# Attention stage: sums of squares and gate products of later batches on GpSimd, all block carries on VectorE, the last keys' product in halves

## What was changed

- Batches 1 to 3: GpSimd adds the squares (`magnitude`), with the floor for the logarithm now added as a bias on ScalarE. ScalarE also makes the factor's linear part in one more pass (into `t0`); VectorE makes the factor `u0`; GpSimd multiplies both gates by it.
- VectorE makes the block carries of all four batches; GpSimd made those of batches 1 and 2.
- GpSimd joins the segments of batches 1 and 2 as before, now between the sum and the gate products of the batch after.
- The negated imaginary gate (`minus`) moves on ScalarE from chunk 1 to chunk 4.
- The last batch's keys are divided and multiplied in two halves, and TensorE starts to turn the first half when it is ready.

```diff
 # GpSimd
+            def magnitude(b, par):
+                u0, u1, u2 = gate_parts(par)
+                pool.wait_ge(squares_ready, b + 1)
+                T.tensor_tensor(u0, u0, u1, ALU.add).then_inc(sum_ready, 1)
+
+            def make_gates(b, par):
+                u0, u1, u2 = gate_parts(par)
+                pool.wait_ge(factor_ready, b)
+                T.tensor_tensor(u1, are[:, :, :], u0, ALU.mult)
+                T.tensor_tensor(u2, aim[:, :, :], u0, ALU.mult).then_inc(unit_ready, 1)
+
             def step(i, par, follow, scan_follows):
                 chain.restart()
-                if follow and CARRY_IN[i + 1] == "gpsimd":
-                    carry_in(pool, T, chain, i + 1, 1 - par)
                 if scan_follows:
-                    join(i + 2, par)
+                    magnitude(i + 2, par)
+                if follow:
+                    join(i + 1, 1 - par)
+                if scan_follows:
+                    make_gates(i + 2, par)
 
             join(0, 0)
-            join(1, 1)
+            magnitude(1, 1)
+            make_gates(1, 1)
             batches(step)
 # ScalarE
-                chain.link(nc.scalar.activation(u1, u0, ACT.Ln))
+                if half is None:
+                    chain.link(nc.scalar.activation(u1, u0, ACT.Ln, bias=consts["tiny"][:, 0:1]))
+                else:
+                    chain.link(nc.scalar.activation(u1, u0, ACT.Ln))
                 chain.link(nc.scalar.activation(u1, u1, ACT.Exp, scale=-0.5, bias=consts["log_max"][:, 0:1]))
+                if half is None:
+                    nc.scalar.activation(t0, u1, ACT.Identity, scale=-EPS / MAG_MAX, bias=consts["unity"][:, 0:1])
                 nc.scalar.activation(u2, u1, ACT.Square, scale=1.0 / MAG_MAX).then_inc(done(rsqrt_ready, half), 1)
...
-                    if scan_follows and c == 1:
-                        minus(i + 2, par)
                     if follow and c == 3:
                         norm_squares(i + 1, 1 - par)
+                    if scan_follows and c == 4:
+                        minus(i + 2, par)
 # VectorE
-                chain.link(V.tensor_scalar(u2, u1, -EPS / MAG_MAX, 1.0, ALU.mult, ALU.add))
-                chain.link(V.scalar_tensor_tensor(u0, u1, 1.0, u2, ALU.min, ALU.mult))
+                if half is None:
+                    V.scalar_tensor_tensor(u0, u1, 1.0, t0, ALU.min, ALU.mult).then_inc(factor_ready, 1)
...
+            def make_k_in_halves(b, par):
+                factor = are[:, :, :]
+                dve.wait_ge(norm_inverse_ready, b + 1)
+                chain.link(V.tensor_tensor(factor, t0, t1, ALU.mult))
+                dve.wait_ge(k_loaded, (b + 1) * 16)
+                for half in range(2):
+                    part = span(half)
+                    chain.link(V.scalar_tensor_tensor(factor[:, part, :], factor[:, part, :], 2.0, t1[:, part, :],
+                                                      ALU.subtract, ALU.mult))
+                    chain.link(V.tensor_tensor(kin[:, part, :], factor[:, part, :], kin[:, part, :], ALU.mult))
+                    V.tensor_tensor(tilde[:, 0, part, :, :], kin[:, part, :].unsqueeze(2).broadcast_to([P, J // 2, 2, D]),
+                                    unit[:, par, part, 1:3, :], ALU.mult).then_inc(done(k_ready, half), 1)
...
-                if scan_follows:
-                    magnitude(i + 2, par)
                 mask(i, 0)
                 mask(i, 1)
                 if follow and i > 0 and JOIN_SEGMENTS[i + 1] == "vector":
                     join_segments(dve, V, chain, i + 1, 1 - par)
                 if scan_follows:
                     rsqrt(i + 2, par)
+                    scale(i + 2, par)
                 mask(i, 2)
...
-                if scan_follows:
-                    scale(i + 2, par)
-                    make_gates(i + 2, par)
                 mask(i, 3)
                 split_weights(1)
                 if follow:
-                    if CARRY_IN[i + 1] == "vector":
-                        carry_in(dve, V, chain, i + 1, 1 - par)
+                    carry_in(dve, V, chain, i + 1, 1 - par)
                     apply_carry(i + 1, 1 - par)
...
-                if follow:
+                if scan_follows:
                     make_k(i + 1, 1 - par)
+                elif follow:
+                    make_k_in_halves(i + 1, 1 - par)
...
             scan(dve, V, chain, 0, 0, 1, JB)
             join_blocks(dve, V, chain, 0, 0)
-            magnitude(1, 1)
             dve.wait_ge(one_ready, 2)
             join_segments(dve, V, chain, 0, 0)
             rsqrt(1, 1)
+            scale(1, 1)
             carry_in(dve, V, chain, 0, 0)
             apply_carry(0, 0)
             make_q(0, 0)
-            scale(1, 1)
-            make_gates(1, 1)
             norm(0)
 # TensorE
                     if g == NG:
+                        pe.wait_ge(*((k_ready, b + 1) if b < B - 1 else (done(k_ready, 0), 1)))
+                    if g == NG + NG // 2:
                         pe.wait_ge(k_ready, b + 1)
```

More of the change, by code:

```diff
@@ L30, in _constants @@
     log_max = sb("log_max", [P, 1])
+    unity = sb("unity", [P, 1])
+    tiny = sb("tiny", [P, 1])
     in_range = sb("in_range", [P, 48])
@@ L42, in _ @@
             nc.gpsimd.memset(log_max[:, :], LOG_MAX)
+            nc.gpsimd.memset(unity[:, :], 1.0)
+            nc.gpsimd.memset(tiny[:, :], TINY)
             nc.gpsimd.memset(in_range[:, :], 1.0)
@@ L51, in _ @@
                                     base=0, pattern=[[1, P]], channel_multiplier=-1).then_inc(ready, 1)
-    return dict(ident=ident, causal=causal, eps=eps, q_one=q_one, log_max=log_max,
+    return dict(ident=ident, causal=causal, eps=eps, q_one=q_one, log_max=log_max, unity=unity, tiny=tiny,
                 in_range=in_range, bad=bad, ready=ready, count=2, bad_ready=bad_ready)
@@ L390, in _attention_phase @@
         rsqrt_ready = sem("rsqrt_ready")
+        factor_ready = sem("factor_ready")
         unit_ready = sem("unit_ready")
@@ L427, in _attention_phase @@
         range_summed = sem("range_summed")
-        early = {s: sem(f"early_{n}") for n, s in dict(a_loaded=a_loaded, squares_ready=squares_ready, sum_ready=sum_ready,
+        early = {s: sem(f"early_{n}") for n, s in dict(a_loaded=a_loaded, k_ready=k_ready, squares_ready=squares_ready, sum_ready=sum_ready,
                                                        rsqrt_ready=rsqrt_ready, unit_ready=unit_ready).items()}
@@ L458, in _attention_phase @@
         JOIN_SEGMENTS = ("vector", "gpsimd", "gpsimd", "vector")
-        CARRY_IN = ("vector", "gpsimd", "gpsimd", "vector")
         SPARE = HH * C2
@@ L792, in scale @@
                 u0, u1, u2 = gate_parts(par, half)
-                chain.link(V.tensor_scalar(u2, u1, -EPS / MAG_MAX, 1.0, ALU.mult, ALU.add))
-                chain.link(V.scalar_tensor_tensor(u0, u1, 1.0, u2, ALU.min, ALU.mult))
+                if half is None:
+                    V.scalar_tensor_tensor(u0, u1, 1.0, t0, ALU.min, ALU.mult).then_inc(factor_ready, 1)
+                else:
+                    chain.link(V.tensor_scalar(u2, u1, -EPS / MAG_MAX, 1.0, ALU.mult, ALU.add))
+                    chain.link(V.scalar_tensor_tensor(u0, u1, 1.0, u2, ALU.min, ALU.mult))
             def make_gates(b, par, half=None):
```

## The computation

```python
def _attn_ref(q, k, v, a_re, a_im):          # B, H, S, D = 4, 8, 768, 48
    mag = np.sqrt(a_re * a_re + a_im * a_im)
    scale = np.minimum(mag, 0.999) / (mag + 1e-06)
    a_re_n, a_im_n = (a_re * scale, a_im * scale)
    ...
    for t in range(S):
        ar, ai = (a_re_n[:, :, t, :, None], a_im_n[:, :, t, :, None])
        new_re = ar * S_re - ai * S_im
        new_im = ar * S_im + ai * S_re
        kv = np.einsum('bhd,bhe->bhde', k[:, :, t], v[:, :, t])
        S_re, S_im = (new_re + kv, new_im)
        y[:, :, t] = np.einsum('bhd,bhde->bhe', q[:, :, t], S_re)
```

## Where the time went without the edit

| | |
|---|---|
| median of 3 runs | 887.76 us (885.87 to 887.98) |
| the profiled execution, its span | 884.22 us, 882.4 us |
| VectorE (DVE) busy, whole span | 705.1 us |
| ScalarE (ACT) busy | 552.9 us |
| GpSimd (POOL) busy | 319.4 us |
| TensorE (PE) busy | 672.7 us |

### Profiler output for the unedited kernel

The page is one execution under the profiler, slowest core; times in us unless marked ns, Lnnn a source line. Parts: engine busy times, 40 slices in busy tenths (PEclk is TensorE's granted clock), DMA queues, the critical chain, the costliest instruction groups (busy, mean ns, idle before and its releaser), DMA issues. The chain is left out here.

```text
span 882.4 us, 11988 instructions
## 1 busy us (share of the span) xinstructions
PE 672.7 (76%) x4130; PEld 606.4 (69%) x4131; DVE 705.1 (80%) x999; ACT 552.9 (63%) x860; POOL 319.4 (36%) x312
## 2 busy tenths in 40 slices
PE   0027358775857595697899999999999999999960
PEld 0017358664856594696699889889788888888850
DVE  3999997899899978564778798888788878888750
ACT  5151455365536334664889878978787987987830
POOL 0000006100720000001566557657556755765722
PEclk9999975868877898698999999999999999999995
DMA  8230410341005112452001100010100100010002
GB/s 267 107 144 1 161 54 10 134 108 71 19 19 126 55 27 58 167 198 74 1 1 36 37 1 12 26 37 1 37 36 0 36 36 0 0 36 2 0 36 77
DMA packets 50543, 49.58 MB, mean 56 GB/s; under 512 B 29744, under 2 KB 45104, under 8 KB 47920
## 3 DMA queue, kind: packets, MB, share of 16 engines
q1 hardware_dynamic: 38288, 43.28, 14.7%
q10 hardware_dynamic: 10560, 5.52, 2.2%
q0 software_dynamic: 1632, 0.01, 0.1%
HBM read 37.77 MB, written 15.79 MB: 61 GB/s over the span
## 5 line engine op out<-in xcount | busy, mean ns | idle before, releaser
L1442 POOL TENSOR_TENSOR quad<-quad,hsq 128x512 f32<-128x512 f32 x96 | 126.7, 1320 | 90.0 <-ACT hsq L1487 89.7
L1434 POOL TENSOR_TENSOR g_lo<-g,g_hi 128x512 fp32r<-128x512 f32 x96 | 124.5, 1297 | 70.1 <-ACT g_hi L1512 69.9
L1728 PE MATMUL pA<-w_out_hi,g_hi 128*128 128x394 f32 x384 | 132.8, 346 | 6.8 <-DVE rows L1602 4.6
L1730 PE MATMUL pA<-w_out_hi,g_lo 128*128 128x394 f32 x384 | 131.4, 342 | 0.0
L1729 PE MATMUL pA<-w_out_lo,g_hi 128*128 128x394 f32 x384 | 131.3, 342 | 0.0
L1582 DVE SCALAR_TENSOR_TENSOR num<-g,coef,pR 128x512 f32<-128x512 f32 x96 | 71.8, 748 | 73.5 <-ACT pR L1506 68.8
L1712 PE MATMUL pH<-xT_hi,w_in_hi 128*128 128x512 f32 x288 | 117.4, 408 | 8.1 <-DVE g L1592 4.8
L1714 PE MATMUL pH<-xT_hi,w_in_lo 128*128 128x512 f32 x288 | 116.2, 403 | 0.0
L1713 PE MATMUL pH<-xT_lo,w_in_hi 128*128 128x512 f32 x288 | 115.9, 403 | 0.0
L1486 ACT ACTIVATE quad<-pH,coef 128x512 f32<-128x512 f32 x96 | 65.3, 680 | 34.8 <-PE pH L1714 34.7
L1023 PE MATMUL pT<-ident,tilde 128*96 128x128 f32 x192 | 37.9, 364 | 59.9 <-DVE tilde L829 26.8
(11 more groups left out here) (189 smaller groups left out, 1545.2 us busy)
## 6 DMA issues: line engine op xcount, KB each, us to landing
qin<-in_q_dram SPq DMA_DIRECT2D x4, 1152.0 KB, 7.9
vt<-in_v_dram SPq DMA_DIRECT2D x24, 192.0 KB, 3.8
kin<-in_k_dram SPq DMA_DIRECT2D x4, 1152.0 KB, 5.1
x_cols<-xout ACTq DMA_DIRECT2D x48, 96.0 KB, 2.1
xT<-x_cols SPq DMA_DIRECT2D x6, 768.0 KB, 4.3
out_dram<-rows SPq DMA_DIRECT2D x6, 768.0 KB, 3.6
are<-in_a_re_dram SPq DMA_DIRECT2D x3, 1152.0 KB, 5.1
aim<-in_a_im_dram SPq DMA_DIRECT2D x3, 1152.0 KB, 7.6
```

The source lines that it names most:

```text
L1434: nc.gpsimd.tensor_tensor(g_lo[:, f % RG, :], g[:, f % RG, :], g_hi[:, f % RG, :].bitcast(f32), ALU.subtract).then_inc(g_split, 1)
L1442: nc.gpsimd.tensor_tensor(quad[:, t, :], quad[:, t, :], hsq[:, t, :], ALU.add).then_inc(quad_ready, 1)
L1728: T.matmul(pA[t][:, 0:W], g_hi[:, f % RG, ts], w_out_hi[:, f, :], start=(f == 0), stop=False)
L1730: last = T.matmul(pA[t][:, 0:W], g_lo[:, f % RG, ts], w_out_hi[:, f, :], start=False, stop=(f == NF - 1))
```

## Timing with the edit

Slower: a run takes 1.2% more time than it did.

The kernel after takes 896.4 us (median; 895.06 to 897.22) against 886.82 us for the kernel before, measured again beside it: a ratio of 1.0115, 95% interval 1.0079 to 1.015. It is 9.6 us slower; the forecast was 21 us slower. The time lies inside the stated range, near its lower end.

A forecast was written before the change was run, and what follows sets the result against it. VectorE was taken to set the end of the attention stage. Later first applies of 10, 9 and 9 us less 4 us for the halves made +24, taken as 21: 909 us predicted, range 894 to 918.

The forecast's parts named there:

- The engines take turns: Attention stage: VectorE and GpSimd run one instruction at a time on SBUF operands; a VectorE product waited 1.0 us.
- The root chain gets longer by 8 us: Chain to the gates' scaling factor: sum 5.9 instead of 2.5 us, extra ScalarE pass 2.12; VectorE's wait grows some 8 us.
- The two gate products, 11.7 us, hold it up: GpSimd's two gate products, 11.7 us, fall where VectorE begins block carries and their application, and hold it up.
- 3 us off for such overlap: Whole forecast: +24 us was taken as 21, since some of the blocked time falls into waits.
- The sum: Start of first apply later by about 10 us for batch 1's preparation, 9 in each of two following steps; halves -4.
- The keys in halves: Last preparation: ScalarE waits 4.63 us for the keys' transposes; the halves remove about 4 us.
- The strongest way to the other side: GpSimd's long operations overlap freely with VectorE's, steps keep their length, halves' 4 us come out: 883 us; any faster result 7%.

## Looking back

### Why the prediction was right in direction and wrong in size

**The main cause.** The kernel took 896.4 us against 886.82 us because GpSimd's long operations came onto VectorE's path in two ways, which add up. From the end of the first batch's scan to the end of the last batch's, the changed kernel takes 271.28 us and the kernel before 253.56 us. GpSimd's gate products hold up VectorE's block carries: with them alone put back on VectorE this stretch is 9.7 us shorter (890.54 us for the kernel, ratio to the kernel before 1.0033, interval 0.9991 to 1.0074). And GpSimd's sum of squares lengthens the chain that VectorE waits for: with it alone put back the stretch is 6.7 us shorter (891.86 us, ratio 1.0065, interval 1.0036 to 1.0094). With both back it is 16.4 us shorter, and the kernel takes 883.07 us where the kernel before took 884.41 us beside it (ratio 0.995, interval 0.9914 to 0.9986).

**"The engines take turns": right.** The prediction read from a VectorE product of 3.55 instead of 2.55 us beside a GpSimd product that VectorE and GpSimd work on SBUF one instruction at a time. After the change a copy of 96 columns took 4.94 us, and with two GpSimd products added to the kernel before, read by nobody, two VectorE products took 6.37 and 6.38 us instead of 2.55 us, each ending 2.42 us after the GpSimd product that held it. The Trainium skill, page "SBUF — State Buffer", section "Who interferes with whom", says that VectorE and GpSimd share a port pair under an exclusive lock held for the whole instruction; the trace agrees, in 5.05 us for an instruction of 0.31 us.

**"The root chain gets longer by 8 us": nearly right.** The prediction let VectorE's wait for the scaling factor grow by 8 us, by the slower sum and one more pass on ScalarE. In the second step VectorE's wait for it was 4.20 us and is 6.24 us, and VectorE's last block join instruction now stands 4.74 us behind GpSimd's sum: 6.8 us more. Set against VectorE's own sum of 2.5 us, which went off the same stretch, VectorE's part of the root begins 4.3 us later in each of three batches. Half of that, 2.2 us, is the additional ScalarE pass: it is still there when the sum alone is put back, and it took only 1.36 us off VectorE.

**"The two gate products, 11.7 us, hold it up": the step that failed.** The prediction charged both GpSimd products in full, in each of three batches, as time that VectorE's block carries are held up. The block carries take 2.07 us undisturbed. After the change they took 11.67 us in the prologue, 9.18 and 9.61 us in the two steps: held for 9.6, 7.1 and 7.5 us, together 24.2 us (8.1 us a batch) where 3 x 11.7 = 35.1 us were charged. Of the 10.9 us too many, some 5 us are the length: 5.9 us for 2304 columns was scaled up from 1.22 us for 480, and GpSimd took 5.06 us; by these two rows 0.2 us of an operation are fixed, and the scaling had multiplied them. Another 5 us are the place: in both steps the first product ran beside two pairs of masks, which kept their 1.28 us and were not held, so half of it cost nothing. The prediction took 3 us off for such overlap; the over-charge was 11 us. On the length, the Trainium skill, page "GPSIMD Engine Reference", section 3.1, gives 4497 ns for a sum of 2048 columns; scaled to 2304 that is an estimate of 5.06 us, which agrees with the 5.06 to 5.11 us that sums and products took where nothing held them. On the masks, the Trainium skill, page "SBUF — State Buffer", same section as above, says that a VectorE instruction with at most one input in SBUF does not contend with GpSimd, unless it runs in one of VectorE's modes that use both port pairs; the masks have their other input in TensorE's banks, and the trace agrees. One input in SBUF is not enough by itself: the copy and the `TENSOR_SCALAR` that were held for almost 5 us have no more than one. A `TENSOR_SCALAR` of 2304 columns took 1.36 us in the kernel before where a product of as many took 2.55 us, which would fit such a mode; the mode itself no run here shows.

**The sum.** Forecast were 10, 9 and 9 us for prologue and steps, 28 us; the trace shows 7.5, 4.5 and 5.7 us, 17.7 us. The prediction's own terms (8 and 11.7 us more, 9.0 us of work gone, and 2.2 us of carries back in the two steps) make 10.7 us for the prologue and 12.9 us for each step; it did not say what brought the steps down to 9 us. The trace of the kernel before has part of it: in the first step VectorE waited 2.90 us for GpSimd's block carries, in the second its gate products were held for 1.9 us, and both went away. So some 4 us of credit too much made up for a part of what was charged too much, 10.9 us for the products and 3.6 us for the chain. (In the prologue the first product that applies the carries starts 16.4 us later after the first batch's scan, but 8.9 us of gate work that came after it are gone; the stage as a whole is 7.5 us longer.)

**The keys in halves** were put at 4 us, taken from ScalarE's wait of 4.63 us. That wait fell to 0.58 us, and one of 2.24 us came for the second half. The stretch from the keys' first operation to the first mask is 23.01 us before and 18.19 us after, 4.8 us less, with the granted clock at 0.70 before and 0.91 after; alone in the kernel before the halves brought a ratio of 0.9969, within an interval of 0.993 to 1.0008, so their worth in time is not shown. The change as a whole so comes to 17.7 - 4.9 - 0.9 = 11.9 us between the two traces, 9.6 us between the medians. The difference of the two lies within what single executions of these kernels differ by.

**The strongest way to the other side**, free overlap of the two engines at 883 us, did not come. That the kernel without GpSimd's long operations took the same time (883.07 us) says nothing for it: there they do not overlap, they are gone.

### What to carry to other kernels

In this kernel, moving element-wise work from a busy VectorE to an idle GpSimd freed nothing where VectorE then worked on SBUF itself: count GpSimd's whole duration (here 5.1 us) against VectorE's (2.5 us), and take off only what falls beside VectorE's waits or its instructions on TensorE's banks. Before moving an operation off the busiest engine, look whether that engine waits for its result: a sum twice as long, at the head of a chain, delayed VectorE although VectorE had less to do, and so did one more ScalarE pass of 2.2 us in that chain, for 1.36 us of VectorE's work. Price an operation from a row of its own size, or from two rows that give the fixed part.

### What the runs showed that was not expected

- The masks, with one operand in TensorE's banks, ran at full speed beside a GpSimd product (1.28 us a pair).
- The two engines alternate: GpSimd's second product waited for the VectorE instruction that had waited for its first (6.33 us instead of some 4.0 us), so here a queue of two products did not hold VectorE for both at once.
- A GpSimd product of a tile with itself, in place, took 4.0 us, a product or sum of two tiles 5.06 to 5.11 us, both on 2304 columns.
- TensorE's granted clock in the third step differed between kernels that ask nothing new of TensorE. In the kernel with sum and gate products back on VectorE it was 0.51 from 309 to 330 us, near the lower of its two levels (1.2 GHz), and VectorE waited 9.92 us for one chunk's outputs; in the kernel before it was 1.00 in that stretch, and the wait 1.46 us. In both, TensorE had just made the step's first scores and then paused, for 1.18 and for 1.56 us. Why the clock fell in one and not in the other stays open; the executions of each changed kernel that was tried in the experiments spread over 5 to 12 us, and this is a candidate for it that was not tested. TensorE's windows, with the granted clock after the busy times (PE, PEld, DVE, ACT, POOL), of the kernel with both back, then of the kernel before:

```profile
309.00:330.00 21.00, 20.16 (x127) 18.95 (x127) 9.57 (x37) 5.31 (x13) 0.00 (x0) 0.51 0.04 11
```

```profile
309.00:330.00 21.00, 20.25 (x236) 19.00 (x236) 16.41 (x41) 7.55 (x16) 0.00 (x0) 1.00 0.11 29
```
